# Causal mask moved from matmuls to the row maximum, and the sink product stacked in three parts

### Which function is being tuned?

```python
# q, k, v: (4, 8, 768, 64) float32
scores = scale * np.matmul(q, k.transpose(0, 1, 3, 2))
keep = is_sink | in_window                 # key < 4, or 0 <= query - key < 128
scores = np.where(keep, scores, -1000000000.0)
scores = scores - np.max(scores, axis=-1, keepdims=True)
a = np.exp(scores)
a = a / (np.sum(a, axis=-1, keepdims=True) + 1e-09)
return np.matmul(a, v).astype(np.float32)
```

### What was edited?

The mask is no longer accumulated into the scores by a matmul. VectorE adds it, multiplies by the negated scale, writes the result back into PSUM and takes the minimum, with one instruction for each head. The scale therefore leaves the rounding of q, and the exponentials read with scale -1. The sink probabilities are written three times by GpSimd, turned to 96 rows and split: rows 0 to 31 and 64 to 95 hold the rounded part and rows 32 to 63 the rest; the sink values are held as rounded, rounded and rest. One float32r matmul over 96 rows takes the place of the float32 matmul over 32. The sink values are split once, in step 2, on ScalarE and VectorE. The sums' reciprocals are taken at the end of the step after the last exponentials of a block and no longer at the start of the normalisation, one step later.

```diff
-    put("masks", np.where(keep, 0.0, NEG))
+    put("masks", np.where(keep, 0.0, NEG / SCALE))
...
-    vsink = sb("vsink", [H * NSINK, B, D], F32)
+    vsink = sb("vsink", [3 * H * NSINK, B, D], F32R)
-    psink = sb("psink", [P, H, NSINK], F32)
+    psink = sb("psink", [P, 3, H, NSINK], F32)
-    sinkT = sb("sinkT", [H * NSINK, P], F32)
+    sinkT = sb("sinkT", [3 * H * NSINK, P], F32R)
-    masks = sb("masks", [P, 4, KEYS], BF16)
-    identb = sb("identb", [P, P], BF16)
+    masks = cst("masks").rearrange("p (a n) -> p a n", a=4)
...
-                pe.matmul(out, identb[:, :], masks[:, i if i < 2 else 2 + i % 2, lo:], start=True, stop=False,
-                          skip_group_check=True)
-                pe.matmul(out, q_parts[:, g % 2, h, :], hi, start=False, stop=False,
+                pe.matmul(out, q_parts[:, g % 2, h, :], hi, start=True, stop=False,
                           skip_group_check=True)
...
-                    pe.wait_ge(small_loaded, 16 * (4 + H))
+                    pe.wait_ge(vsink_split, 1)
...
-        pe.wait_ge(setup, 1)
+        pe.wait_ge(dram["const_loaded"][0], 16)
...
-            nc.scalar.activation(q_hi, q, ACT.Copy, scale=SCALE).then_inc(q_rounded, 1)
+            nc.scalar.copy(q_hi, q).then_inc(q_rounded, 1)
...
-                                         bias=nmax[:, s % 2, hh:hh + 1],
+                                         bias=nmax[:, s % 2, hh:hh + 1], scale=-1.0,
...
+            if isinstance(b, int) and b == 0 and s == 2:
+                act.wait_ge(vsink_loaded, 16 * H)
+                for rows in (low, mid):
+                    last = nc.scalar.copy(vsink[rows, :, :], vsink_raw)
+                last.then_inc(vsink_hi, 1)
...
-            nc.vector.scalar_tensor_tensor(out=q_hi[lower], in0=q[lower], scalar=SCALE, in1=q_hi[lower].bitcast(F32),
-                                           op0=ALU.mult, op1=ALU.subtract).then_inc(q_split, 1)
+            nc.vector.tensor_tensor(q_hi[lower], q[lower], q_hi[lower].bitcast(F32), ALU.subtract)\
+              .then_inc(q_split, 1)
...
-
-            nc.vector.tensor_reduce(nmax[:, s % 2, :], s_ps[s % 2][:, :, lo:KEYS], AX.X, ALU.max, negate=True)\
-              .then_inc(max_ready, 1)
+            dve.sem_inc(dve_steps, 1)
+            for hh in range(2):
+                scored = s_ps[s % 2][:, hh, lo:KEYS]
+                last = nc.vector.tensor_tensor_reduce(scored, scored, masks[:, i if i < 2 else 2 + i % 2, lo:], -SCALE,
+                                                      LARGE, ALU.add, ALU.min, nmax[:, s % 2, hh:hh + 1])
+            last.then_inc(max_ready, 1)
...
-
-        def normalise(g, b):
+            if j % 4 == PAIRS - 1:
+                g = j // 4
+                dve.wait_ge(sink_hi, b * NBLK + (g + 1))
+                nc.vector.tensor_tensor(sinkT[mid, :], sink_ps[mid], sinkT[mid, :].bitcast(F32), ALU.subtract)\
+                  .then_inc(sink_ready, 1)
+
+        def invert_sums(g, b):
             dve.wait_ge(probs_ready, b * STEPS + 4 * g + 4)
...
+            if s % 4 == 0 and has(b, s - 1):
+                invert_sums((s - 1) // 4, b)
+            if s == 2 and isinstance(b, int) and b == 0:
+                dve.wait_ge(vsink_hi, 1)
+                nc.vector.tensor_tensor(vsink[top, :, :], vsink_raw, vsink[low, :, :].bitcast(F32), ALU.subtract)\
+                  .then_inc(vsink_split, 1)
...
-        nc.vector.tensor_copy(identb[:, :], ident)
-        nc.vector.tensor_copy(masks[:, :, :].rearrange("p a n -> p (a n)"), cst("masks")).then_inc(setup, 1)
...
-            nc.gpsimd.tensor_copy(psink[:, :, :], probs[:, g % 2, :, P:SIDE]).then_inc(sink_gathered, 1)
+            nc.gpsimd.tensor_copy(psink[:, :, :, :], probs[:, g % 2, :, P:SIDE].unsqueeze(1)
+                                  .broadcast_to([P, 3, H, NSINK])).then_inc(sink_gathered, 1)
```

More of the change, by code:

```diff
@@ L48 @@
 SCALE = DH ** -0.5
+LARGE = 3.0e38
 TMAX = 32
@@ L154, in attention @@
     m_ps = ps("attn_misc", [P, 512], F32)
-    sink_ps, logit_ps, rank_ps, total_ps = (m_ps[0:H * NSINK, 0:P], m_ps[:, 128:136], m_ps[:, 136:144],
+    sink_ps, logit_ps, rank_ps, total_ps = (m_ps[0:3 * H * NSINK, 0:P], m_ps[:, 128:136], m_ps[:, 136:144],
                                             m_ps[:, 144:152])
+    low, mid, top = (slice(i * H * NSINK, (i + 1) * H * NSINK) for i in range(3))
+    vsink_raw = stream.staging[low, 0:2, :].rearrange("p a (b n) -> p (a b) n", b=2)
     raw_loaded = [sem("raw_loaded_even"), sem("raw_loaded_odd")]
@@ L172, in attention @@
     sink_turned = sem("sink_turned")
+    sink_hi = sem("sink_hi")
+    vsink_loaded = sem("vsink_loaded")
+    vsink_hi = sem("vsink_hi")
+    vsink_split = sem("vsink_split")
     sink_gathered = sem("sink_gathered")
@@ L262, in _ @@
         for h in range(H):
-            sp.dma_start(vsink[h * NSINK:(h + 1) * NSINK, :, h * DH:(h + 1) * DH],
-                         dram["vsink"][h * NSINK:(h + 1) * NSINK]).then_inc(small_loaded, 16)
+            sp.dma_start(vsink_raw[h * NSINK:(h + 1) * NSINK, :, h * DH:(h + 1) * DH],
+                         dram["vsink"][h * NSINK:(h + 1) * NSINK]).then_inc(vsink_loaded, 16)
         for i in range(2, NBLK):
@@ L324, in turn @@
                 pe.wait_ge(sink_gathered, b * NBLK + (g + 1))
-                pe.transpose(sink_ps, psink[:, :, :].rearrange("p h n -> p (h n)"), ident).then_inc(sink_turned, 1)
+                pe.transpose(sink_ps, psink[:, :, :, :].rearrange("p r h n -> p (r h n)"), ident)\
+                  .then_inc(sink_turned, 1)
         def weigh(j, b):
@@ L370, in rank @@
             if isinstance(b, int) and b == 0 and g == 0:
-                pe.wait_ge(setup, 2)
+                pe.wait_ge(setup, 1)
             pe.wait_ge(onehot_ready, b * NBLK + (g + 1))
@@ L440, in out_T @@
                     act.wait_ge(out_ready, b * NBLK + g)
-                nc.scalar.copy(sinkT[:, :], sink_ps).then_inc(sink_ready, 1)
+                nc.scalar.copy(sinkT[:, :], sink_ps).then_inc(sink_hi, 1)
         def step(s, b):
@@ L474, in _ @@
         walk(act, step)
+    dve_steps = sem("dve_steps")
     @block.vector
@@ L485, in prepare_gate @@
             nc.vector.tensor_copy(before, cst("before")).then_inc(setup, 1)
-            dve.wait_ge(small_loaded, 16 * (4 + H))
+            dve.wait_ge(small_loaded, 16 * 4)
             nc.vector.tensor_copy(modalf[:, :], modal[:, :].rearrange("p (g w) -> p g w", w=2)[:, :, 0])\
@@ L529, in normalise @@
             nc.vector.reciprocal(rsum[:, :], denom[:, :]).then_inc(norm_own, 1)
+        def normalise(g, b):
             dve.wait_ge(norm_own, b * 2 * NBLK + (2 * g + 2))
@@ L588, in _ @@
         nc.gpsimd.memset(dram["zeros"], 0.0).then_inc(dram["zeros_ready"], 1)
-        nc.gpsimd.memset(vsink[:, :, :], 0.0).then_inc(vsink_zero, 1)
+        nc.gpsimd.memset(vsink_raw, 0.0).then_inc(vsink_zero, 1)
         def scatter(g, b):
```

### What did one profiled run look like?

The page is one execution under the profiler, slowest core; times in us unless marked ns, Lnnn a source line. Parts: engine busy times, 40 slices in busy tenths (PEclk is TensorE's granted clock), DMA queues, the critical chain, the costliest instruction groups (busy, mean ns, idle before and its releaser), DMA issues. The chain is left out here.

```text
span 1093.8 us, 23696 instructions
## 1 busy us (share of the span) xinstructions
PE 1025.9 (94%) x5796; PEld 851.0 (78%) x5797; DVE 519.7 (48%) x1510; ACT 497.9 (46%) x1258; POOL 264.0 (24%) x359
## 2 busy tenths in 40 slices
PE   7999999999759999999999999948999999999996
PEld 5887888878647888888887888737888888888884
DVE  4877767777746363265353663464311133111132
ACT  4777767777515443355352552414322243222242
POOL 3343433333630111113111111111211112111121
PEclk8999989999869999999999999979999999999998
DMA  6334333345139151153233551016511115111110
GB/s 222 128 132 164 128 139 143 117 168 191 59 119 334 44 190 40 40 182 123 102 116 112 187 186 40 30 45 251 187 43 46 42 53 176 49 39 49 39 39 3
DMA packets 45123, 122.88 MB, mean 112 GB/s; under 512 B 6060, under 2 KB 6940, under 8 KB 42016
## 3 DMA queue, kind: packets, MB, share of 16 engines
q1 hardware_dynamic: 36064, 99.44, 26.4%
q0 software_dynamic: 8880, 22.43, 5.8%
q10 hardware_dynamic: 144, 0.60, 0.1%
HBM read 98.86 MB, written 25.46 MB: 114 GB/s over the span
## 5 line engine op out<-in xcount | busy, mean ns | idle before, releaser
L866 PE MATMUL h_ps<-slots,xhi 128*128 (+1 forms) x440 | 181.1, 412 | 5.3 <-DVE xlo L1018 4.9
L866 PE MATMUL y_ps<-slots,hThi 128*128 x440 | 181.3, 412 | 3.9 <-DVE hTlo L1074 3.9
L868 PE MATMUL y_ps<-slots,hTlo 128*128 x440 | 174.9, 397 | 0.0
L867 PE MATMUL y_ps<-slots,hThi 128*128 x440 | 174.6, 397 | 0.0
L867 PE MATMUL h_ps<-slots,xhi 128*128 (+1 forms) x440 | 173.7, 395 | 0.0
L868 PE MATMUL h_ps<-slots,xlo 128*128 (+1 forms) x440 | 173.3, 394 | 0.0
L1074 DVE TENSOR_TENSOR hTlo<-hT_ps,hThi 128x512 fp32r<-128x512 f32 x110 | 70.9, 686 | 179.7 <-ACT hThi L997 179.5
L1018 DVE TENSOR_TENSOR xlo<-x_ps,xhi 128x512 fp32r<-128x512 f32 x57 | 39.4, 691 | 240.0 <-ACT xhi L972 238.7
L966 ACT ACTIVATE hid<-h_ps 128x512 f32<-128x512 f32 x110 | 65.9, 599 | 192.1 <-PE h_ps L868 192.1
L992 ACT ACTIVATE yrow<-y_ps,paybuf 128x512 f32<-128x512 f32 x55 | 37.9, 689 | 218.2 <-PE y_ps L868 218.2
L339 PE MATMUL attn_out<-values,probsT 128*128 128x64 f32 x704 | 100.3, 287 | 8.6 <-DVE probsT L230 5.1
(11 more groups left out here) (173 smaller groups left out, 1721.0 us busy)
## 6 DMA issues: line engine op xcount, KB each, us to landing
staging<-in_w SPq DMA_DIRECT2D x48, 1024.0 KB, 6.7
raw<-in_qk SPq DMA_DIRECT2D x24, 1040.0 KB, 4.9
xin<-bucket SPq DMA_DIRECT2D x57, 256.0 KB, 2.7
values<-in_v SPq DMA_DIRECT2D x24, 256.0 KB, 5.0
bucket<-zeros POOLq DMA_DIRECT2D x10, 264.0 KB, 2.3
bucket<-zeros SPq DMA_DIRECT2D x6, 264.0 KB, 2.1
paybuf<-bucket POOLq DMA_DIRECT2D x55, 8.0 KB, 2.2
consts<-in_consts ACTq DMA_DIRECT2D x1, 584.0 KB, 7.0
```

The costliest lines, as they stand in the source:

```text
L866: pe.matmul(out, lhs_hi[:, c, :], hi, start=(start and k == 0), stop=False, skip_group_check=True)
L867: pe.matmul(out, lhs_hi[:, c, :], lo, start=False, stop=False, skip_group_check=True)
L868: mm = pe.matmul(out, lhs_lo[:, c, :], hi, start=False, stop=(stop and k == len(chunks) - 1), skip_group_check=True)
```

### How long did it take before?

| | before |
|---|---|
| time, median of three runs | 1090.52 us (1090.51 to 1090.9) |
| the profiled execution's own time | 1095.37 us |
| its span in the profile | 1093.8 us |
| PE busy | 1025.9 us (94%) |
| DVE busy | 519.7 us (48%) |
| ACT busy | 497.9 us (46%) |
| POOL busy | 264.0 us (24%) |

### What did the forecast say?

TensorE was taken as only just the bound, with VectorE taking over after the change. Blocks fall from about 11.3 to 10.8 us, giving 0.5 us in each of 24, 12 us in all: 1079 us, range 1063 to 1099.

### What happened to the run time?

The kernel now needs 2.3% more time.

The changed kernel takes 1113.5 us (median of four runs, 1111.39 to 1122.11) against 1090.51 us before. The ratio estimated over the runs is 1.0226, with a 95% interval of 1.0178 to 1.0273: it is slower by 23 us. That is clear of the noise, but whether it is more than 2% is not settled.

What follows compares the result with a forecast made beforehand.

Steps and rivals of the forecast that it cites:

- The bound before: In the attention TensorE is only just the bound, busy 17.46 and 17.56 of 18 us; a four-step block takes about 11.3 us.
- What TensorE sheds: Per attention block, 0.93 us for the mask matmuls and 0.65 us for the sink product, leaving about 9.7 us.
- What VectorE gains: In the attention, 0.3 us more a step and 0.25 us for the subtraction: 1.45 us a block, about 10.3 us.
- The step that failed: from the loads to the block: VectorE becomes the attention's limit at about 10.3 us; its fixed-order waits and ScalarE's chain make the block 10.8 us.
- The stated way to a loss: Mask instructions near 0.65 us each with read: VectorE over 11.5 us a block, kernel near 1100 us; slower overall had 0.26.
- The clock: In the attention, TensorE waiting in every step may lose granted clock; named within the way to a loss, without own size.
- The start: Before the attention blocks, scores starting earlier without the masks' cast is about cancelled by splitting the sink values in step 2.

### Why was the prediction wrong?

**What made the kernel slower.** The main cause is the mask on VectorE. Putting only the mask back into the matmuls, with the rest of the change kept, gave 1081.71 us against 1113.5: it is worth 32 us, and turns a loss of 23 us into a gain of 9. Most of it is there with the clock left aside: blocks at full clock took 12.03 us in the mean against 10.98, over twenty blocks some 21 of the 24.5 us between the two traces. The rest goes with the granted clock, 0.92 against 0.98 between 40 and 280 us. In the changed kernel the mask acts through VectorE's fixed order of work, in two ways. Two instructions with their accumulator reads take 0.95 us together from the first start to the end of the last read (120.02 to 120.97 us in the trace), where one reduction took 0.70. And the later work on VectorE now falls beside GpSimd's subtraction on k, where three of its instructions run 1.11 us longer in most blocks. With TensorE's work as in the changed kernel but the plain reduction on VectorE, a block took 11.0 us in the mean, and 10.42 where no instruction was so lengthened; with the two instructions it took 12.11 us, and 11.00 us in the one round of the trace without the lengthening. So of the 1.7 us between the two, 0.6 go to the mask instructions themselves and 1.1 to the collisions. That the collisions cause the length is read from durations that add up; no run moved GpSimd's work away. Without the stacked sink product the same move of the mask cost only 0.3 us a block at full clock (11.61 against 11.31); with it, 1.05.

**The bound before: right as far as it went.** The forecast took TensorE as the bound, busy 17.5 of 18 us. Its 262 us for 92 steps are 11.4 us a block and not 11.3, but at full clock 11.31 us was measured. But busy is not the same as bound: with the mask matmuls merely left out of the kernel before, a block shortened only from 11.31 to 11.02 us in the mean.

**What TensorE sheds: right as a load, wrong as time.** Forecast were 0.93 us a block for the mask, 0.65 for the sink product, and 9.7 us of work left. The trace has 9.8 us of work. The mask's share was worth 0.3 us of a block where its matmuls alone were left out, and 0.2 us on top of the stacked sink product (10.62 to 10.43 us in like blocks). The stacked sink product alone brought a block from 11.31 to 10.9 us, 0.4 of the 0.65.

**What VectorE gains: 0.3 us too small.** Forecast were 0.3 us a step for the maximum and 0.25 us a block for the subtraction, 10.3 us in all; measured 0.26, 0.28, and 10.63 us. The forecast took the other operations at the lengths they had before, and some of these change with what GpSimd does at the time: the score of the expert choice took 0.57 us at 123.42 while GpSimd worked from 123.23 to 123.97, and 0.22 us in the kernel before; the split of q took 0.81 us where GpSimd's subtraction was under way when it started, and 0.42 otherwise. The kernel before had such collisions too, but fewer: in a block of 11.11 us (from 112.67 us) one instruction is lengthened by 0.5 us (the sums' denominators, 0.65 us against 0.17), and in its blocks of 11.6 us a split of q at 0.98 us. The Trainium skill, in "VectorE: DVE Perf Modes", section "Two Vector instructions with no wait between them", calls the second SBUF read interface shared with GpSimd. The trace agrees for the split of q, whose two inputs lie in SBUF: 0.81 against 0.42 us. The same section says that an operation that writes out its accumulator is two instructions, and the trace shows the read as a row of its own, 127 ns on average.

**The step that failed: from the loads to the block.** The forecast set the longer of the two loads, 10.3 us, and added 0.5 us for waits, 10.8 us a block. It came to 12.11 us with loads of 10.63 and 9.8, so the waits are 1.48 us over VectorE's load and not 0.5, and the load itself holds 1.11 us of collisions with GpSimd that the forecast had no term for. The two engines take turns on one path: 8.94 us of VectorE's chain and then 3.17 us in which TensorE multiplies, turns, gates and scores before VectorE can go on. What lengthens VectorE's chain lengthens the block: the 1.11 us of longer instructions turn a round of 11.00 us (7.83 and 3.17) into one of 12.11. TensorE's savings count only in the last quarter. By the one round that was free of such collisions, the path alone would give 11.0 us a block (an estimate): below the 11.31 us of before, and near the forecast's 10.8. The stated way to a loss had 0.65 us for each instruction with its read and was not needed; 0.48 us was enough.

**The clock: named in passing, not priced.** With the mask on VectorE alone the kernel took 1119.03 us; with the mask matmuls kept beside it, which adds work, 1098.07 us, and the granted clock between 40 and 280 us rose from 0.86 to 0.97. At full clock the blocks of the two are nearly equally long (11.61 and 11.54 us) and the first kernel starts its blocks 4.4 us earlier (19.60 against 23.97 us), so some 21 of the 29 us lost there, or more, were clock. Between the two profiled executions it was not the cause of the loss: between 40 and 280 us the clock was 0.92 against 0.94, and over twenty blocks, from the second interval on, the length at full clock alone (12.03 against 11.31 us in seventeen, 10.61 against 9.62 in the three that are the first of a batch element) gives 15.2 us, more than the 13.8 us by which the twenty together are longer. But the profiled execution of the kernel before, 1095.37 us at a clock of 0.960, was 4.9 us slower than its median, and so the profiles hold 17 of the 23 us. The clock probably has a share in the other 6: other runs of the kernel before go from 1086.55 us at 0.970 to 1096.15 us at 0.958, and those of the changed kernel from 1111.39 us at 0.949 to 1122.11 us at 0.936. No run separates that share. How the changed kernel would fare with the matmuls kept was not tried.

**The start: left at zero, cost 1.4 us.** The scores do start earlier: the mask change alone brought the first copy of the sink probabilities from 23.17 to 19.60 us. The splitting of the sink values, two casts of 1.9 us on ScalarE and 2.28 us on VectorE in step 2, takes more than that back. The two nearly cancel, as forecast: 24.55 us.

**In one sentence.** Both loads came out near their estimates, VectorE's partly by luck, since 1.11 us of it is collisions, twice what the kernel before had; the block did not, because it is set by a path that runs through both engines: 1.6 us more of VectorE's busy time, most of it on that path and much of it instructions lengthened beside GpSimd, weigh more than 1.3 us less of TensorE's, most of it beside the path.

### What carries over to other kernels?

Before moving work from an engine that looks full to one with a fifth of its time free, follow one period of the timeline from a wait back to the same wait: what is moved onto that path counts in full, what is taken off beside it counts for little. Look also at what the moved work shifts: an instruction that did not change can take twice as long once it falls beside another engine's. Leaving the work out altogether prices the relief in one run; here it was 0.3 us a block, a third of what the busy time said, and less than the 0.26 us a step, 1.0 us a block, that the new engine pays. Parts of a change should be timed apart: the stacked sink product and the early reciprocals were a gain of 0.75% that the mask buried.

### What did the runs show of the hardware?

A VectorE instruction and one of GpSimd can lengthen each other. For the split of q, the one that started second was the longer: in the changed kernel the split started at 127.46 us, 0.25 us into a subtraction of GpSimd's, and took 0.79 us; at 55.85 it started 0.04 us ahead of one and took its 0.42 us, and GpSimd's took 1.00 us instead of 0.75. With the plain reduction and no mask, the blocks of 10.4 and of 11.5 us at full clock differ in two such lengthened instructions, 1.1 us together.

Less work for TensorE can cost time through its clock. With the mask matmuls dropped and VectorE's work equal, the same block took 11.76 us at full clock but 14.2 us where the clock fell to half for part of it, and this befell 8 of 23 blocks; with the matmuls kept, the longest block before the last took 13.41 us. Leaving the mask matmuls out of the kernel before, with nothing in their place, likewise took the clock between 40 and 280 us from 0.94 to 0.91. Three-microsecond windows of the kernel with the mask on VectorE alone show one such fall: TensorE had been busy for 2.25 of 3 us ahead of it.

```profile
215.00:218.00 3.00, 2.25 (x15) 1.80 (x14) 2.83 (x8) 1.78 (x7) 1.18 (x2) 1.00 0.33 61
218.00:221.00 3.00, 3.00 (x14) 2.16 (x12) 2.16 (x9) 1.09 (x4) 0.00 (x0) 0.57 0.92 380
221.00:224.00 3.00, 3.00 (x16) 3.00 (x16) 1.79 (x6) 2.84 (x12) 0.90 (x1) 0.50 0.00 1
224.00:227.00 3.00, 3.00 (x24) 3.00 (x23) 2.63 (x13) 0.95 (x2) 0.94 (x1) 0.79 0.00 0
227.00:230.00 3.00, 2.77 (x25) 2.56 (x25) 2.23 (x8) 2.45 (x12) 2.12 (x4) 1.00 0.23 90
```

At 0.50, that is 1.2 GHz, it is busy all of the time, with 16 matmuls in 3 us against 25 in the last window, where the clock is full again, 2.4 GHz. The Trainium skill, in "TensorE: Matmul & The Clock Gate", section "What's actually happening", says that the clock gate is set by how busy TensorE has been recently. The runs agree in direction, 0.86 against 0.97 with the matmuls as the only lasting difference. What in the missing matmuls tips it was not isolated.
